# Top-k masks as ScalarE ReLU and GpSimd subtraction in the first attention tiles of a fused attention and MoE kernel

**Profiler page.** How to read it: one execution, slowest core, us unless ns; L and a number is a source line. 1 busy time by engine, 2 the same in 40 slices (tenths; PEclk the granted TensorE clock), 3 DMA queues, 4 the chain that set the end, 5 groups by cost and what they waited for, 6 DMA issues and landing times.

```text
span 1214.1 us, 19552 instructions
## 1 busy us (share of the span) xinstructions
PE 1182.4 (97%) x6644; PEld 1061.5 (87%) x6644; DVE 893.9 (74%) x1551; ACT 696.0 (57%) x1252; POOL 658.1 (54%) x402
## 2 busy tenths in 40 slices
PE   5888999999999999999999999999999999999998
PEld 5777989899999998999889999999999988998877
DVE  7999997988988951456756665656565648887876
ACT  7777766677777654442343333333333337887776
POOL 4867876565666668753497666666666630000000
PEclk8899999999999999999999999999999999999999
DMA  8034334243342332332232232222222122222230
GB/s 183 26 93 153 106 104 148 70 130 103 104 139 72 113 104 88 122 113 72 92 115 96 70 95 69 95 69 88 61 94 69 44 77 71 70 74 84 87 130 36
DMA packets 148391, 113.16 MB, mean 93 GB/s; under 512 B 30688, under 2 KB 122848, under 8 KB 148320
## 3 DMA queue, kind: packets, MB, share of 16 engines
q1 hardware_dynamic: 148320, 112.24, 29.8%
HBM read 105.14 MB, written 7.08 MB: 92 GB/s over the span
## 4 chain that ended last, share of the span: by engine, by line
PE 87%; DVE 11%; issue 2%; ACT 0%; POOL 0%; DMA 0%; DVEq 0%
PE ps L1106 17%; PE ps L935 15%; PE ps L948 15%; PE ps L1167 14%; PE ps L1292 8%; PE ps L1236 8%; DVE top L1771 5%; DVE work L1773 5%; PE ps L820 3%; PE ps L800 2%; PE ps L764 2%; PE ps L815 1%; PE ps L1048 0%; PE ps L1226 0%; PE ps L751 0%
## 5 line engine op out<-in xcount | busy, mean ns | idle before, releaser
L2203 POOL TENSOR_TENSOR w_lo<-w_raw,w_hi 128x1024 fp32r<-128x1024 f32 x90 | 219.2, 2435 | 130.5 <-ACT w_hi L1319 67.0
L1319 ACT ACTIVATE w_hi<-w_raw 128x1024 fp32r<-128x1024 f32 (+1 forms) x172 | 179.8, 1046 | 0.6 <-DMA w_raw<-in_k 0.6
L1771 DVE MAX8 top<-work 128x8 f32<-128x576 f32 x216 | 152.2, 746 | 0.0
L935 PE MATMUL ps<-x_hi,w_hi 128*128 128x384 f32 (+3 forms) x384 | 128.7, 335 | 1.2 <-POOL x_lo L2198 0.9
L935 PE MATMUL ps<-x_hi,w_lo 128*128 128x384 f32 (+3 forms) x384 | 127.4, 332 | 0.0
L935 PE MATMUL ps<-x_lo,w_hi 128*128 128x384 f32 (+3 forms) x384 | 127.2, 331 | 0.0
L1928 DVE SCALAR_TENSOR_TENSOR h_lo<-m_r,h_hi 128x384 fp32r<-128x384 f32 x96 | 115.7, 1207 | 1.2
L2246 POOL TENSOR_TENSOR w_lo<-w_raw,w_hi 128x1024 fp32r<-128x1024 f32 x24 | 58.0, 2417 | 108.0 <-ACT w_hi L1319 108.0
L1106 PE MATMUL ps<-w_hi,h_lo 128*128 128x512 f32 x296 | 116.2, 392 | 0.0
L1106 PE MATMUL ps<-w_lo,h_hi 128*128 128x512 f32 x296 | 116.0, 392 | 0.0
L1106 PE MATMUL ps<-w_hi,h_hi 128*128 128x512 f32 x296 | 115.4, 390 | 0.0
(11 more groups left out here) (212 smaller groups left out, 3279.3 us busy)
## 6 DMA issues: line engine op xcount, KB each, us to landing
w_raw<-in_moe_w SPq DMA_DIRECT2D x288, 256.0 KB, 2.9
w_raw<-in_moe_w_in SPq DMA_DIRECT2D x32, 256.0 KB, 2.7
w_raw<-in_moe_w_out SPq DMA_DIRECT2D x32, 256.0 KB, 3.0
spill<-y_out SPq DMA_DIRECT2D x5, 768.0 KB, 4.5
y_in<-spill SPq DMA_DIRECT2D x5, 768.0 KB, 4.4
vones<-in_v SPq DMA_DIRECT2D x8, 256.0 KB, 5.6
q_parts<-in_q SPq DMA_DIRECT2D x8, 256.0 KB, 4.1
out<-acc SPq DMA_DIRECT2D x8, 256.0 KB, 2.8
```

What stands on the lines that cost most here:

```text
L935: last = nc.tensor.matmul(ps[:, bank, 0:w], wt[:, s, 0, c * P:(c + 1) * P], xt[:, c, token:token + w], start=(n == 0), stop=(n == len(term ...
L1319: return nc.scalar.activation(dst, src, ACT.Copy)
L1771: last = v_.max(top[:, b, op // 2, :], src)
L2203: g_.tensor_tensor(w_lo[:, s, :, :].rearrange("p a n -> p (a n)"), w_raw[:, s, :, :].rearrange("p a n -> p (a n)"), w_hi[:, s, :, :].rearr ...
```

**Starting point.**

- median of 3 runs: 1217.52 us (1215.28 to 1217.56)
- profiled execution's own time, its span: 1215.87 us, 1214.1 us
- TensorE matmul busy: 1182.4 us, 97% of the span
- VectorE busy: 893.9 us, 74%
- ScalarE busy: 696.0 us, 57%
- GpSimd busy: 658.1 us, 54%
- chain that ended last: PE 87%, DVE 11%, issue 2%

**Task.**

```python
scores = scale * np.matmul(q, k.transpose(0, 1, 3, 2))
kth = np.partition(scores, -top_k, axis=-1)[..., -top_k:-top_k + 1]     # top_k = 32
mask = scores >= kth
scores = np.where(mask, scores, -1000000000.0)
scores = scores - np.max(scores, axis=-1, keepdims=True)
attn = np.exp(scores)
attn = attn / (np.sum(attn, axis=-1, keepdims=True) + 1e-09)
out = np.matmul(attn, v)
...
h = np.maximum(x @ w1[e], 0.0)        # for each expert e, out += P[:, e] * (h @ w2[e])
```

**Patch.** Tiles 0, 1 and 2 (all heads but one) and the odd heads of tile 3 are now masked away from VectorE. For a pair, ScalarE multiplies the thresholds by 2^80 and takes Relu(2^80 * (threshold - score)) of each head's scores, which is 0 for a kept score and huge for others; GpSimd subtracts that from the exponentials, and the copy of the transposed result clips what is negative to 0. The compare on GpSimd is gone.

```diff
--- before.py
+++ after.py
@@ -121,6 +121,7 @@
         vones = sb("vones", [P, B, KC, H, DV], where=early)
         late_q = sb("late_q", [P, 2, 2, P], F32R, where=early)
         negmax = sb("negmax", [P, 4], where=early)
+        big_t = sb("big_t", [P, 4], where=early)
         o_sb = sb("o_sb", [P, H, DV], where=early)
         rsum = sb("rsum", [P, H], where=early)
         rinv = sb("rinv", [P, H], where=early)
@@ -166,7 +167,7 @@
         id_zero, consts, v_ones, acc_zero = sem("id_zero"), sem("consts"), sem("v_ones"), sem("acc_zero")
         k_tr, k_copied, q_tr, q_copied = sem("k_tr"), sem("k_copied"), sem("q_tr"), sem("q_copied")
         s_ready, s_copied, topk = sem("s_ready"), sem("s_copied"), sem("topk")
-        chosen, pool_masked = sem("chosen"), sem("pool_masked")
+        threshold, below, pool_masked = sem("threshold"), sem("below"), sem("pool_masked")
         nm_ready, e_ready, p_tr, pt_copied = sem("nm_ready"), sem("e_ready"), sem("p_tr"), sem("pt_copied")
         pv_done, o_copied, r_sum, r_inv = sem("pv_done"), sem("o_copied"), sem("r_sum"), sem("r_inv")
         xn_done, x_tr, x_copied, x_split = sem("xn_done"), sem("x_tr"), sem("x_copied"), sem("x_split")
@@ -202,7 +203,8 @@
         OPS = 2 * ROUNDS
         MASKED = OPS - 1
 
-        POOL_ALL, POOL_TILES = MIX - 2, MIX - 1
+        POOL_ALL, POOL_TILES = MIX - 1, MIX
+        BIG = 2.0 ** 80
 
         def pool_masks(T, h):
 
@@ -220,6 +222,10 @@
             else:
                 before = (T * NPAIR + h // 2) * 2 * OPS - pool_masks(POOL_TILES, 0)
             return before + 2 * op + h % 2 + 1 + TWO
+
+        def pool_pairs(T, h):
+
+            return T * NPAIR + h // 2
 
         def wait_masked(engine, T, h):
 
@@ -1406,11 +1412,25 @@
                 nc.scalar.activation(e_sb[:, h % 4, :], score_tile(T, h), ACT.Exp,
                                      bias=negmax[:, h % 4:h % 4 + 1], scale=SCALE).then_inc(e_ready, 1)
 
+            def masks_below(T, h):
+
+                heads = [k for k in (h, h + 1) if by_pool(T, k)]
+                if not heads:
+                    return
+                act.wait_ge(topk, topk_value(T, h + 1, OPS - 2))
+                at = h % 4
+                nc.scalar.mul(big_t[:, at:at + 2], top[:, at:at + 2, ROUNDS - 1, 7], BIG).then_inc(threshold, 1)
+                act.wait_ge(threshold, pool_pairs(T, h) + 1)
+                for k in heads:
+                    b = k % 4
+                    nc.scalar.activation(s_sb[:, b, :], s_sb[:, b, :], ACT.Relu, bias=big_t[:, b:b + 1],
+                                         scale=-BIG).then_inc(below, 1)
+
             def probs_copied(T, h):
                 act.wait_ge(p_tr, head(T, h) + 1 + E_BUFS)
-                last = copy(pT[:, h % 2, :, :].rearrange("p c n -> p (c n)"), ps[:, PT_BANK, :])
+                last = nc.scalar.activation(pT[:, h % 2, :, :].rearrange("p c n -> p (c n)"), ps[:, PT_BANK, :], ACT.Relu)
                 if h % 2 == 1:
-                    last = copy(p_rest[:, :], ps[:, O_BANK, 0:P])
+                    last = nc.scalar.activation(p_rest[:, :], ps[:, O_BANK, 0:P], ACT.Relu)
                 last.then_inc(pt_copied, 1)
 
             def output_copied(T, h, reused=True):
@@ -1476,6 +1496,8 @@
                 for h in range(H):
                     late, late_on = (T - 1, before) if h < 4 else (T, True)
                     expert, f = chunk_at(T, h)
+                    if late_on and h % 2 == 0:
+                        masks_below(late, (h - 4) % H)
                     if not early and h % 2 == 0 and (h > 0 or not isinstance(T, int) or T > MIX):
                         output_copied(T - 1 if h <= 4 else T, (h - 5) % H)
                     if isinstance(T, int) and (T, h) == (1, 6):
@@ -1760,6 +1782,8 @@
                         dve.wait_ge(topk, topk_value(T, h, op) - TWO)
                         if op == 0 and isinstance(T, int) and T == PARKED:
                             dve.wait_ge(park_copied, h + 1)
+                            if h < 4:
+                                wait_masked(dve, T, h - 4)
                         elif op == 0:
                             dve.wait_ge(s_copied, scored(T, h) + 1 + FREE)
                         if op == MASKED:
@@ -2263,6 +2287,8 @@
                 for h in range(H):
                     expert, f = chunk_at(T, h)
                     hidden_low(expert, f)
+                    if isinstance(T, int) and (T, h) == (MIX, 1):
+                        mask(T - 1, 7)
                     if h in (3, 5):
                         normalised(T - 1, h // 4)
                     if h == 1 and in_twos(T):
@@ -2279,12 +2305,9 @@
             def mask(T, h):
 
                 b = h % 4
-                pool.wait_ge(topk, topk_value(T, h, OPS - 2))
                 pool.wait_ge(e_ready, head(T, h) + 1)
-                g_.tensor_scalar(s_sb[:, b, :], s_sb[:, b, :], top[:, b, ROUNDS - 1, 7:8], None,
-                                 ALU.is_ge).then_inc(chosen, 1)
-                pool.wait_ge(chosen, pool_masks(T, h) + 1)
-                g_.tensor_tensor(e_sb[:, b, :], e_sb[:, b, :], s_sb[:, b, :], ALU.mult).then_inc(pool_masked, 1)
+                pool.wait_ge(below, pool_masks(T, h) + 1)
+                g_.tensor_tensor(e_sb[:, b, :], e_sb[:, b, :], s_sb[:, b, :], ALU.subtract).then_inc(pool_masked, 1)
 
 
             pair_low(1)
@@ -2317,33 +2340,40 @@
             for h in range(4, H):
                 mask(1, h)
             normalised(1, 0)
+            mask(2, 0)
             mask(2, 1)
             normalised(1, 1)
             queries_low(3)
             split_lo(0, 0)
             x_low(1)
             split_lo(1, 1)
+            mask(2, 2)
             mask(2, 3)
             chunk_a(*chunk_at(2, 5))
             chunk_a(*chunk_at(2, 6))
             hidden_low(*chunk_at(2, 7))
+            mask(2, 4)
             mask(2, 5)
             split_lo(4, 0)
             hidden_low(*chunk_at(3, 0))
             split_lo(5, 1)
             hidden_low(*chunk_at(3, 1))
+            mask(2, 6)
             mask(2, 7)
             split_lo(6, 2)
             chunk_a(*chunk_at(3, 2))
             normalised(2, 0)
             normalised(2, 1)
             chunk_a(*chunk_at(3, 3))
+            mask(3, 1)
             hidden_low(*chunk_at(3, 4))
             x_low(2)
             split_lo(9, 1)
             chunk_a(*chunk_at(3, LAG))
+            mask(3, 3)
             for h in range(LAG + 1, H):
                 chunk_a(*chunk_at(3, h))
+            mask(3, 5)
             tile_with_chunks(MIX)
             with pool.Fori(MIX + 1, NT - 1) as T:
                 tile_with_chunks(T)
```

**Outcome.** New time over old: 1.0306, so slower.

The kernel took 1253.20 us as a median of six runs (1250.48 to 1258.03), against 1215.97 us for the kernel before (1215.28 to 1217.56, six runs). The ratio is 1.0306 with a 95% interval of 1.0292 to 1.0321: 37 us slower. The prediction was 1214.5 us with a range of 1211 to 1219, so it had both the size and the side wrong. It started from 1217.5 us, the median of the three runs then known; against the six runs even no effect at all would have come to 1216.0 us.

The account below looks back on a forecast made before the run. It took VectorE to bind the ramp until about 150 us, then TensorE; of TensorE's 4.4 us idle about 3 would come back, so 1217.5 - 3 = 1214.5 us, range 1211 to 1219.

Parts of the forecast that it names:

- the delay from threshold to mask falls from 6.3 us for a pair to about 4: Attention ramp, masks of a head pair: time from VectorE's threshold to finished mask falls from 6.3 us to about 4.
- in tiles 0 and 1 VectorE never stops, so I expect nothing from them: Tiles 0 and 1: VectorE's work stays the same and it never stops, so no gain expected there.
- ScalarE was busy for 38 of 50 us, which leaves it room: Ramp: ScalarE gains some 1.8 us a pair, going from 38 to about 45 of 50 us busy, which leaves room.
- tile 2 loses 5 to 6 us of VectorE time, all on the path: Tile 2: removing four VectorE masks saves some 5 to 6 us of VectorE time, all on the path.
- The rival: Tiles 2 and 3: ScalarE, waiting in fixed order, limits at over 12 us a pair; costs 3 us, 1220.5; slower 0.16.

**Why the prediction was wrong.**

**The main cause.** The change made ScalarE, with its new ReLU, a relay between VectorE's threshold and GpSimd's mask, and ScalarE comes to it late, because it works in a fixed order. In the kernel before, GpSimd waited for the threshold itself and masked while ScalarE and TensorE finished the step before. After, masking, transposing, copying scores and the product with the values stand in one line behind the output copy of the step before. Moving the same ScalarE instructions ahead of that copy took the kernel from 1253.2 to 1223.2 us, against 1216.0 before: 30 of the 37 us are the place. What the place brought includes what the clock (below) gave back: 13.8 us of the 34.4 us between the two profiled runs are TensorE's busy time at the same matmuls. ScalarE waited 13.2 us at output copies in the changed kernel, 2.1 us in the one with the masks ahead of them (18 to 210 us of each); in the kernel before it waited 17.2 us at them, and no mask stood behind.

**The step "the delay from threshold to mask falls from 6.3 us for a pair to about 4" failed.** It added up durations and left out when ScalarE would be free. For the second pair of tile 0, VectorE's thresholds were out at about 30.9 us; ScalarE took them up at 37.66 us, and the first mask was ready at about 40.3, the second at 41.65. Before, they were ready at 34.0 and 37.21. So from both thresholds to both masks it went from 5.9 us to 10.7, not to about 4. The durations were right (0.72 us a ReLU, 1.4 us a subtraction); the queue in front of them was the cost.

**The step "in tiles 0 and 1 VectorE never stops, so I expect nothing from them" failed.** It took the path of before to be the path of after. From 20 to 60 us VectorE's busy time fell from 40.00 to 31.26 us, and the third to fifth pair took 12.4, 14.0 and 15.6 us from start to start, where they had taken 9.6, 9.7 and 10.6. The new way for only the heads of before, mostly tiles 0 and 1, already cost 24 us (1239.5 us).

**The step "ScalarE was busy for 38 of 50 us, which leaves it room" was off.** Room in a busy share is not slack. With about 23 us of independent ScalarE work added to the kernel before, and nothing else, it took 1226.1 us, 10.8 us more; with 12 extra transposes on TensorE in the even heads of tiles 0 and 1 it took 1222.9 us, 7.3 us more. VectorE shows as the one full engine of the ramp, but work added to either of the others delays it. I read this as a loop between ScalarE and TensorE that is nearly as long as VectorE's work; its length was not measured, and a lower clock (0.66 from 20 to 60 us, where it had been 0.79) may be part of what the ScalarE work cost. In the other direction the ReLU's length mattered little: cut to 8 columns in the changed kernel, which leaves out most of the mask, it gave back 5.6 us of 37.

The Trainium skill, "Perfetto Trace Analysis", section "Identifying the Most-Contended Engine", says to find the engine with the highest occupancy and optimize it first. By that rule, taken for the ramp alone (VectorE was busy for 40.00 of 40 us from 20 to 60 us, no other engine for more than 34.21), VectorE is the target, as I took it. These runs show what the rule leaves out: VectorE got less work and the kernel slower, since the relief was paid for on engines that had less slack than their busy time shows.

**The step "tile 2 loses 5 to 6 us of VectorE time, all on the path" had the size right and the effect wrong.** The four masks took 0.80, 1.28, 2.57 and 1.08 us, 5.7 in all, but the masks on GpSimd came later than they had on VectorE. Where the way of before was kept (two GpSimd operations a mask) and GpSimd took tile 2 whole, the kernel took 1223.5 us, 8 us more, and with tile 3's odd heads 1230.2 us. GpSimd's order in tile 2 holds weight splits of 2.4 us; in the second of these kernels it reached the masks of a pair at 118.45 us whose thresholds were out by 113.5, and TensorE stood for 3.89 us.

**The rival was the right mechanism at a tenth of its size.** The prediction did name ScalarE, waiting in fixed order, as the limit of the ramp at over 12 us a pair, and priced it at 3 us because it looked only at tiles 2 and 3. From the third pair on most did take 12 to 17 us (at best 10.3), over four tiles. Another term was missing altogether:

**The clock.** The mean granted clock was 0.59 from 20 to 60 us where it had been 0.79, a mix of the levels of 1.2 and 2.4 GHz (from 44 to 60 us it was 0.50, the lower level). In that stretch TensorE had stood idle for up to 4.57 us at a time, before for up to 2.77, and its four transposes of the pair followed above took 1.09 us after a wait of 4.35 us, instead of 0.61. TensorE's busy time rose by 14.7 us at the same 6,644 matmuls. Twelve extra transposes of a constant ahead of each even head's wait raised the clock there to 0.89 and the kernel became 6.3 us quicker (1246.9 us), so the lower clock is a cost of its own, at least of that size; how much of the 14.7 us it is in all isn't settled. The Trainium skill, "TensorE: Matmul & The Clock Gate", section "What's actually happening", says that the throttled state is the default and that activity releases it. The changed kernel agrees: with activity added, the granted clock went from 0.59 to 0.89. The kernel before doesn't show it: the same filler left its clock at 0.79.

What stays open: with the masks in the better place and the heads of before, the kernel still took 1220.2 us, 4.2 us over the kernel before. The added ScalarE work may be the reason, but no run took it away in that place. No version tried beats the kernel before.

**What to carry to other kernels.**

Before a step is handed to another engine, ask at what time in its fixed order that engine reaches it, and what it waits for just ahead; durations and busy shares don't tell. Where a producer and a consumer are joined by one wait, be wary of putting a third engine between them, as here, unless that engine is known to be idle at that moment. When one engine shows 100% busy, try how much slack the next ones have (a microsecond of added work each) before moving work to them.

**What the runs showed of the hardware.**

Work added to TensorE made a kernel faster: 12 transposes ahead of each even head's wait, 1253.2 to 1246.9 us, with the granted clock from 20 to 60 us at 0.89 instead of 0.59. The same filler in tiles 0 and 1 of the kernel before left the clock at 0.79 and cost 7.3 us, so it isn't a remedy in general.

A VectorE mask with two full inputs had no fixed length: 0.80 to 2.57 us for one shape from 85 to 160 us of the kernel before. The longest, from 123.55 to 126.12 us, lay over this GpSimd operation:

```profile
123.13 2.37 POOL L2203 TENSOR_TENSOR w_lo<-w_raw,w_hi 128x1024 fp32r<-128x1024 f32 x1
```

It ended 0.62 us after GpSimd's. Two more masks of tile 2 did the same. The one of 1.28 us, at 112.69, began while GpSimd had this split of tokens under way, and ended 0.61 us after it:

```profile
112.09 1.27 POOL L2198 TENSOR_TENSOR x_lo<-x_f,x_hi 128x512 fp32r<-128x512 f32 x1 [1.91 <-ACT x_hi L1319]
```

The one of 1.08 us, at 135.69, ended 0.61 us after a GpSimd operation that ran to 136.16 us. The mask of 0.80 us, at 101.19, had no GpSimd operation running as it began; there GpSimd was the later one, and its operation at 101.36 took 1.11 us where the next of the same line and shape, at 106.00, took 0.61. The Trainium skill, "SBUF — State Buffer", section "Summary: rules for kernel authors", says that with two inputs on VectorE and GpSimd reading SBUF, the second to issue blocks until the first is done; these four cases agree. So a part of the 5.7 us of VectorE time in tile 2 was waiting for GpSimd, about 2.5 us by the shortest mask's 0.80 us (an estimate).
